# Who makes the low parts of a Strassen weight form: VectorE in place of GpSimd, with new orders on three queues

## The chip, the cores and the metric

The kernel runs on one core of a Trainium2 chip. The metric is the device time of one execution in microseconds. Before the change three runs took 591.26, 591.37 and 592.24 us (median 591.37).

## The reference, cut to what matters

Inputs are q, k, v of 2 batches, 8 heads, 768 positions and 64 dimensions, and two pairs of weights w_in (512 x 2048) and w_out (2048 x 512), all float32. The computation is a decayed linear attention and two feed-forward layers behind it:

```
state = gamma_h * state + k_t v_t^T ;  y_t = scale * q_t state         (per head, over 768 steps)
x  = y as 1536 tokens x 512
h1 = x @ w_in1 ;  g1 = max(h1,0) + log1p(exp(-|h1|)) ;  x2 = g1 @ w_out1
h2 = x2 @ w_in2 ; g2 = h2 * clip(h2+3, 0, 6) / 6     ;  out = g2 @ w_out2
```

## The kernel before, in words

Every float32 matrix product runs as three TensorE passes (`three_passes`, L876 to L878) in a rounded format: a value is split into a rounded high part and a low part (value minus high part), and hi*hi, hi*lo and lo*hi are summed in PSUM. So each operand needs somebody to round it (ScalarE, mostly) and somebody to subtract (VectorE, "DVE").

The 1536 tokens are three tiles of 512. Tile 0 of a layer goes block by block (16 blocks of 128 hidden columns): `to_hidden` makes a block's h, ScalarE and VectorE apply the activation and split it (`step`, `finish`, `split_g`), `to_model` multiplies it by w_out. In layer 0 the attention's chunks 5 to 11 are woven into the first seven of these blocks. Tiles 1 and 2 are multiplied by w_in together with Strassen's scheme in Winograd's form, in eight rounds per layer: seven products (P0 to P6, six matmuls each) in place of eight. This needs

- forms of x: raw_b (tile 1), raw_c (tile 2) and four sums of them, `raw_t`, made by GpSimd in `combine_x` (L426 to L431), rounded by ScalarE (`round_form`, L531) and subtracted by VectorE (`rest_of_form`, L686);
- forms of w_in per round: seven blocks of 256 columns, four of which are sums. GpSimd makes the sums in `combine_w` (L441 to L446), ScalarE rounds (`round_w` L511 and L512, `round_w_sums` L517), and GpSimd subtracts to get the low parts (L449 on 512 columns, L452 on 256, L455 on 1024); the last of them raises `form_w_ready`, for which P0 of that round waits. The forms lie in two sets that alternate by round;
- VectorE's sums of products (`sum_products`, L737), from which come the four hidden blocks of a round: k = 0 and 1 belong to tile 1, k = 2 and 3 to tile 2. Tile 1's are multiplied by w_out in the round itself, tile 2's wait in `g_c` until the rounds are over. ScalarE's `copy_p1` (L568) copies P0 out of PSUM. Products rotate through four PSUM banks, so each waits until the product four before it has been read.

A round on TensorE is, before: P0 to P2, `to_model` of the block before (12 matmuls), P3 to P6, `to_model` of this round's block k = 0.

Each engine has one queue, written out by hand, and works strictly in that order. SyncE ("SP") issues all loads: a form load waits for `form_w_ready` of the round before, and a w_out load for the split of the one before. Weights land in two staging slots of `stage`.

Of the kernel before, what the change touches and what calls it, by code (L numbers as in the profile page):

```python
# [88 lines left out]
def retention_ffn_kernel(nc, qk_in, kv_in, weights_in, table_in, out):  # L89

    with ExitStack() as ctx:
# [17 lines left out]
        with ExitStack() as att:  # L109
            probs_lead = [sb(f"probs_lead{i}", [P, H * C], at=att) for i in range(2)]  # L110
            lead_in = [(sb(f"qk_lead{i}", [P, 2 * HW], at=att), sb(f"kv_lead{i}", [P, 2 * HW], at=att))
                       for i in range(FIRST)]
            ring_in = [(sb(f"qk{i}", [P, 2 * HW], at=att), sb(f"kv{i}", [P, 2 * HW], at=att)) for i in range(2)]
            q_dec = [sb(f"q_dec{i}", [P, PAIRS, C], at=att) for i in range(2)]
            k_dec = [sb(f"k_dec{i}", [P, H, D], at=att) for i in range(2)]
            probs_ring = sb("probs", [P, H * C], at=att)
            state = [sb(f"state{i}", [P, PAIRS, 2, D], at=att) for i in range(2)]
            table = sb("table", [P, T_WIDTH], at=att)
            sb("gap", [P, 500 + KC * TB], at=att)
            aged = sb("aged", [P, PAIRS, 2 * D], at=att)  # L120
# [69 lines left out]

        mask_landed = sem("mask_landed")
# [23 lines left out]
        form_w_ready = sem("form_w_ready")  # L215
        t_ready = sem("t_ready")
# [188 lines left out]
        def _(pool):  # L405
# [11 lines left out]
            def combine_x(layer):  # L417
                if layer == 0:
                    pool.wait_ge(x_hi_ready, CHUNKS)
                else:  # L420
                    pool.wait_ge(acc_free, NTB * KC)
                    pool.wait_ge(acted, layer * UNITS)
                b1, b2 = raw_b[:, first_k, :], raw_b[:, last_k, :]
                c1, c2 = raw_c[:, first_k, :], raw_c[:, last_k, :]
                t1, t2, t3, t4 = raw_t
                pool.tensor_tensor(t1, c1, b1, ALU.subtract).then_inc(t_ready, 1)  # L426
                pool.wait_ge(t_ready, 4 * layer + 1)
                pool.tensor_tensor(t2, c2, t1, ALU.subtract).then_inc(t_ready, 1)
                pool.tensor_tensor(t3, c2, c1, ALU.subtract).then_inc(t_ready, 1)
                pool.wait_ge(t_ready, 4 * layer + 2)  # L430
                pool.tensor_tensor(t4, t2, b2, ALU.subtract).then_inc(t_ready, 1)  # L431

            def combine_w(layer, p):
                job = form_job(layer, p)
                n = layer * ROUNDS + p
                a11, a12, a21, a22 = (staged(job)[:, i * FORM:(i + 1) * FORM] for i in range(4))
                s1, s2, s3, s4 = (sums[:, i, :] for i in range(4))
                pool.wait_ge(w_landed[job % 2], w_count(job))
                if n:
                    pool.wait_ge(form_w_ready, n)  # L440
                pool.tensor_tensor(s1, a21, a22, ALU.add).then_inc(sums_ready, 1)  # L441
                pool.tensor_tensor(s3, a11, a21, ALU.subtract)
                pool.wait_ge(sums_ready, 3 * n + 1)
# [4 lines left out]
                hi, lo = form_slot(p, 0, 2)  # L448
                pool.tensor_tensor(lo, staged(job)[:, 0:2 * FORM], hi, ALU.subtract)  # L449
                pool.wait_ge(form_w_hi_ready, 3 * n + 2)  # L450
                hi, lo = form_slot(p, 2, 3)
                pool.tensor_tensor(lo, a22, hi, ALU.subtract)  # L452
                pool.wait_ge(form_w_hi_ready, 3 * n + 3)
                hi, lo = form_slot(p, 3, 7)
                pool.tensor_tensor(lo, sums[:, :, :].rearrange("p s n -> p (s n)"), hi, ALU.subtract  # L455
                                   ).then_inc(form_w_ready, 1)
# [18 lines left out]
            for layer in range(LAYERS):  # L475
                combine_x(layer)
                for p in range(ROUNDS):
                    combine_w(layer, p)
# [3 lines left out]
        def _(act):  # L482
# [43 lines left out]
            def round_form(layer, i):  # L526
                if i == 0:
                    act.wait_ge(*((acc_free, NTB * KC) if layer else (x_hi_ready, CHUNKS)))
                if 2 <= i < 6:
                    act.wait_ge(t_ready, 4 * layer + (2, 3, 4, 1)[i - 2])  # L530
                act.activation(forms[i][0][:, :, :], form_source[i], ACT.Copy).then_inc(form_x_hi_ready, 1)  # L531

            def activate(layer, n, h):
                u = unit(layer, n)
                to = lin[:, n % 2, :]
# [9 lines left out]
            def step(layer, f):  # L545
                act.wait_ge(hidden_done, layer * NF + f + 1)
                if f >= 2:
                    act.wait_ge(g_ready, use(layer, 0, f - 2) + 1)
                elif layer:
                    act.wait_ge(acted, unit(layer, f - 2) + 1)  # L550
                activate(layer, f, hidden[f % 2])

            def round_step(layer, p, k):

                act.wait_ge(combined, products(layer, p, (1, 4, 6, 7)[k]))
                if k >= 2:
                    act.wait_ge(g_ready, use(layer, 1, 2 * p + k - 2) + 1)
                elif p:
                    act.wait_ge(acted, round_unit(layer, p, k - 2) + 1)
                else:  # L560
                    act.wait_ge(g_ready, use(layer, 0, NF - 2 + k) + 1)
                activate(layer, NF + 4 * p + k, unit_input(p, k))
# [28 lines left out]
            for layer in range(LAYERS):  # L591
# [42 lines left out]
        def _(dve):  # L634
# [8 lines left out]
            def split_out_lo(layer, tile, p):  # L643
# [5 lines left out]
                last.then_inc(w_ready, 1)  # L649

# [32 lines left out]

            def rest_of_form(layer, i):
# [4 lines left out]
            def finish(layer, n, h, to):  # L689
                dve.wait_ge(lin_ready, unit(layer, n) + 1)  # L690
                if layer == 0:
                    dve.scalar_tensor_tensor(out=to, in0=h, scalar=0.0, in1=lin[:, n % 2, :],
                                             op0=ALU.max, op1=ALU.add).then_inc(acted, 1)
                else:
                    dve.scalar_tensor_tensor(out=to, in0=lin[:, n % 2, :], scalar=6.0, in1=h,
# [22 lines left out]
            def finish_b(layer, p, k):  # L718
                n = NF + 4 * p + k
                finish(layer, n, unit_input(p, k), lin[:, n % 2, :])  # L720

            def split_b(layer, p, k):
                split_g(layer, 1, 2 * p + k, lin[:, k, :], round_unit(layer, p, k) + 1)


            def finish_c(layer, p, k):
                finish(layer, NF + 4 * p + k, unit_input(p, k), g_c[:, 2 * p + 3 - k, :])
# [16 lines left out]
            def strassen_round(layer, p):  # L744
# [4 lines left out]
                finish_b(layer, p, 0)  # L749
                split_b(layer, p, 0)  # L750
                if p == 0 and layer == 0:
                    evacuate_a()
                if last:
                    split_out_lo(layer, 2, 0)
                else:
                    split_out_lo(layer, 1, p + 1)
                sum_products(layer, p, 3, u3(p), product(p, 3), u2(p), ALU.add, 2)
                sum_products(layer, p, 4, c21(p), u3(p), product(p, 4), ALU.subtract, 3)
                sum_products(layer, p, 5, u2(p), product(p, 5), u2(p), ALU.add, None)
                sum_products(layer, p, None, u3(p), product(p, 5), u3(p), ALU.add, None)  # L760
                finish_b(layer, p, 1)
                sum_products(layer, p, 6, u2(p), product(p, 6), u2(p), ALU.add, 5)
                split_b(layer, p, 1)
                finish_c(layer, p, 2)
                if last:
                    split_c(layer, 0)
                finish_c(layer, p, 3)
# [20 lines left out]
            for layer in range(LAYERS):  # L788
                for f in range(NF - 2):
# [28 lines left out]
        def _(pe):  # L818
            def score(g):
# [138 lines left out]
            for layer in range(LAYERS):  # L958
# [11 lines left out]
                for p in range(ROUNDS):  # L970
                    for i in range(3):
# [5 lines left out]
                    for i in range(3, PRODUCTS):  # L977
# [42 lines left out]
```

## Time and profile before

| quantity | value |
|---|---|
| median of three runs | 591.37 us |
| profiled execution, its own time | 590.37 us |
| its span (first to last instruction) | 588.3 us |
| granted TensorE clock over the span | 0.994 |
| TensorE matmul busy | 563.1 us, 96% |
| VectorE busy | 424.8 us, 72% |
| ScalarE busy | 268.7 us, 46% |
| GpSimd busy | 186.6 us, 32% |

"Busy" is the time in which the engine had an instruction under way. Matmul records overlap one another, so the distance between the starts of two matmuls tells the pace, and "idle before" in brackets tells which instruction an engine waited for. PE is TensorE, DVE VectorE, ACT ScalarE, POOL GpSimd.

### The profile page before, as it was taken

The page shows a single profiled execution, that of the slowest core. Times are in us where ns is not written, and L with a number is a line of the kernel's source. Part 1 is how long each engine was busy: PE and PEld are TensorE (multiplying, and loading weights), DVE is VectorE, ACT ScalarE, POOL GpSimd, SP SyncE. Part 2 cuts the span into 40 slices and gives each one's busy share as a digit, 9 for nine tenths or more (in the row PEclk, how much of TensorE's full clock was granted, in tenths as well). Part 3 has the DMA queues.
Part 4 walks back from the last instruction along what each step waited for, and adds up shares of the span by engine and source line. Part 5 has one row for each costly group of instructions (what it writes and reads, how often), then busy time and mean ns, then how long its engine had stood idle before and what let it go on. Part 6 is the DMA issues. An engine that isn't in the chain of part 4 may idle for free.

```text
span 588.3 us, 7493 instructions
## 1 busy us (share of the span) xinstructions
PE 563.1 (96%) x2784; PEld 460.7 (78%) x2784; DVE 424.8 (72%) x598; ACT 268.7 (46%) x435; POOL 186.6 (32%) x152
## 2 busy tenths in 40 slices
PE   8999999799999889989799989999999999999997
PEld 7888888588777667768688868888788888888886
DVE  3766464778777877777766695577789998887663
ACT  1254243468576556666622423345454444434121
POOL 3804323306553445340000060003656655510000
PEclk9999999799999999999999999999999999999999
DMA  8664441222312222111232423323224222221521
GB/s 315 245 215 158 178 150 49 72 71 71 83 61 73 71 72 71 62 36 49 71 100 81 143 72 108 99 80 93 87 71 144 71 72 71 72 72 37 178 72 71
DMA packets 24899, 58.42 MB, mean 99 GB/s; under 512 B 2080, under 2 KB 2080, under 8 KB 24864
## 3 DMA queue, kind: packets, MB, share of 16 engines
q1 hardware_dynamic: 24864, 57.95, 29.8%
q8 instruction: 22, 0.36, 0.3%
q14 instruction: 13, 0.11, 0.1%
HBM read 54.79 MB, written 3.15 MB: 98 GB/s over the span
## 4 chain that ended last, share of the span: by engine, by line
PE 71%; DVE 14%; ACT 8%; issue 4%; DMA 1%; SPq 1%; DVEq 0%; ACTq 0%
PE psum L876 22%; PE psum L877 21%; PE psum L878 21%; DVE g_lo L707 3%; DVE sums_h L737 3%; ACT lin L541 3%; ACT lin L539 2%; ACT lin L537 2%; PE psum L870 2%; PE psum L830 2%; PE psum L859 2%; DVE g_hi L705 1%; PE psum L846 1%; DMA qk_lead<-qk_in 1%; DVE w_out L648 1%
## 5 line engine op out<-in xcount | busy, mean ns | idle before, releaser
L876 PE MATMUL psum<-g_hi,w_out 128*128 128x512 f32 x384 | 152.1, 396 | 12.0 <-DVE g_lo L707 12.0
L877 PE MATMUL psum<-g_lo,w_out 128*128 128x512 f32 x384 | 149.8, 390 | 0.0
L878 PE MATMUL psum<-g_hi,w_out 128*128 128x512 f32 x384 | 149.6, 390 | 0.0
L876 PEld LDWEIGHTS psum<-g_hi,w_out 128*128 128x128 f32 x384 | 72.2, 188 | 33.4 <-DVE g_lo L707 17.7
L876 PE MATMUL psum<-form_hi,w_in 128*128 128x512 f32 x224 | 87.4, 390 | 1.5 <-DVE form_lo L686 1.5
L877 PE MATMUL psum<-form_lo,w_in 128*128 128x512 f32 x224 | 87.2, 389 | 0.0
L878 PE MATMUL psum<-form_hi,w_in 128*128 128x512 f32 x224 | 87.1, 389 | 0.0
L878 PEld LDWEIGHTS psum<-g_hi,w_out 128*128 128x128 f32 x384 | 72.2, 188 | 15.3
L877 PEld LDWEIGHTS psum<-g_lo,w_out 128*128 128x128 f32 x384 | 72.3, 188 | 14.5
L737 DVE TENSOR_TENSOR sums_h<-psum,sums_h 128x512 f32<-128x512 f32 x96 | 63.6, 684 | 12.4 <-PE psum L878 12.4
L441 POOL TENSOR_TENSOR sums<-stage 128x256 f32<-128x256 f32 x16 | 12.4, 778 | 142.6 <-DMA stage<-weights_in 142.6
L876 PE MATMUL psum<-x_hi,w_in 128*128 128x512 f32 x128 | 52.1, 407 | 5.8 <-DVE w_out L641 5.8
L501 ACT ACTIVATE w_out<-stage 128x512 fp32r<-128x512 f32 x64 | 36.4, 622 | 40.9 <-DMA stage<-weights_in 40.9
L543 ACT ACTIVATE lin<-sums_h,three 128x512 f32<-128x512 f32 x32 | 23.2, 726 | 66.1 <-DVE sums_h L737 49.8
L877 PE MATMUL psum<-x_lo,w_in 128*128 128x512 f32 x128 | 50.9, 397 | 0.0
L878 PE MATMUL psum<-x_hi,w_in 128*128 128x512 f32 x128 | 50.9, 397 | 0.0
L876 PEld LDWEIGHTS psum<-form_hi,w_in 128*128 128x128 f32 x224 | 42.0, 188 | 11.1 <-DVE form_lo L686 2.3
L877 PEld LDWEIGHTS psum<-form_lo,w_in 128*128 128x128 f32 x224 | 42.1, 188 | 8.7
L878 PEld LDWEIGHTS psum<-form_hi,w_in 128*128 128x128 f32 x224 | 42.0, 188 | 8.7
L455 POOL TENSOR_TENSOR w_in<-sums,w_in 128x1024 fp32r<-128x1024 f32 x16 | 40.8, 2548 | 13.8 <-ACT w_in L517 13.8
L648 DVE TENSOR_TENSOR w_out<-stage,w_out 128x512 fp32r<-128x512 f32 x64 | 42.4, 704 | 3.2 <-ACT w_out L501 3.2
L707 DVE TENSOR_TENSOR g_lo<-lin,g_hi 128x512 fp32r<-128x512 f32 x32 | 40.5, 1265 | 1.1
(88 smaller groups left out, 835.0 us busy)
## 6 DMA issues: line engine op xcount, KB each, us to landing
stage<-weights_in SPq DMA_DIRECT2D x80, 512.0 KB, 3.8
qk<-qk_in SPq DMA_DIRECT2D x16, 256.0 KB, 3.2
kv<-kv_in SPq DMA_DIRECT2D x6, 512.0 KB, 3.8
qk_lead<-qk_in SPq DMA_DIRECT2D x8, 256.0 KB, 6.6
kv_lead<-kv_in SPq DMA_DIRECT2D x4, 512.0 KB, 8.3
out_t<-raw_b SPq DMA_DIRECT2D x8, 256.0 KB, 4.8
out_t<-g_c SPq DMA_DIRECT2D x4, 256.0 KB, 2.1
table<-table_in SPq DMA_DIRECT2D x1, 518.0 KB, 6.2
```

The costliest lines, as they stand in the source:

```text
L441: pool.tensor_tensor(s1, a21, a22, ALU.add).then_inc(sums_ready, 1)
L455: pool.tensor_tensor(lo, sums[:, :, :].rearrange("p s n -> p (s n)"), hi, ALU.subtract).then_inc(form_w_ready, 1)
L501: last = act.activation(out_slot(u)[0], staged(job)[:, i * DM:(i + 1) * DM], ACT.Copy)
L537: act.activation(to, h, ACT.Abs).then_inc(lin_link, 1)
L541: act.activation(to, to, ACT.Ln, bias=one[:, 0:1]).then_inc(lin_ready, 1)
L543: act.activation(to, h, ACT.Relu, bias=three[:, 0:1]).then_inc(lin_ready, 1)
L648: last = dve.tensor_tensor(lo, staged(job)[:, i * DM:(i + 1) * DM], hi, ALU.subtract)
L707: dve.tensor_tensor(lo, source, hi, ALU.subtract).then_inc(g_ready, 1)
L737: dve.tensor_tensor(to, a, b, op).then_inc(combined, 1)
L876: pe.matmul(to, w[0], x[0], start=start, stop=False)
L877: pe.matmul(to, w[0], x[1], start=False, stop=False)
L878: return pe.matmul(to, w[1], x[0], start=False, stop=stop)
```

## The change

Six edits. (1) The three low-part subtractions of w_in's forms leave GpSimd and become `rest_of_w` on VectorE: for round 0 ahead of `split_out_lo(1, 0)`, for round p + 1 behind `split_b(p, 1)` in round p. (2) The sums of x leave GpSimd: in layer 0 VectorE makes three of them chunk by chunk while the attention runs, from PSUM (`chunk_of_sums`), and the fourth after block 9 (`fourth_sum`); in layer 1 one each after blocks 4, 5 and 6. TensorE's scores of chunks 9, 10 and 11 wait for the sums of the chunk before. (3) TensorE's round becomes P0 to P4, `to_model` of the block before, P5 and P6, `to_model` of block k = 0. (4) The block k = 3 of a round is activated and finished in the next round, behind `copy_p1` on ScalarE and behind the sums of P1 and P2 on VectorE. (5) The linear part of tile 2's blocks is written straight into `g_c` in place of the two `lin` buffers, so blocks k = 2 and 3 no longer wait for `g_ready`. (6) VectorE's and ScalarE's queues in a round are reordered as shown. A padding tensor in the attention's part of SBUF is resized so that the sums may be written there early.

```diff
 # GpSimd
-            def combine_x(layer): ...
 # combine_w
-                pool.wait_ge(form_w_hi_ready, 3 * n + 1)
-                pool.tensor_tensor(lo, staged(job)[:, 0:2 * FORM], hi, ALU.subtract)
-                pool.wait_ge(form_w_hi_ready, 3 * n + 2)
-                pool.tensor_tensor(lo, a22, hi, ALU.subtract)
-                pool.wait_ge(form_w_hi_ready, 3 * n + 3)
-                pool.tensor_tensor(lo, sums..., hi, ALU.subtract).then_inc(form_w_ready, 1)
 # ScalarE, round p
                     copy_p1(layer, p)
+                    if p:
+                        round_step(layer, p - 1, 3)
+                    round_step(layer, p, 0)
                     if not last:
                         round_w(layer, p + 1)
-                    round_step(layer, p, 0)
+                        round_w_sums(layer, p + 1)
                     if p == 0:
                         evacuate(layer, 0)
                     if last:
                         split_out_hi(layer, 2, 0)
                     else:
-                        round_w_sums(layer, p + 1)
                         split_out_hi(layer, 1, p + 1)
-                    for k in range(1, 4):
-                        round_step(layer, p, k)
+                    round_step(layer, p, 1)
+                    round_step(layer, p, 2)
+                round_step(layer, ROUNDS - 1, 3)
 # VectorE, new
+            def rest_of_w(layer, p):
+                for first, last, raw, hi_count in ((0, 2, staged(job)[:, 0:2 * FORM], 1),
+                                                   (2, 3, staged(job)[:, 3 * FORM:4 * FORM], 2),
+                                                   (3, 7, sums[:, :, :].rearrange("p s n -> p (s n)"), 3)):
+                    dve.wait_ge(form_w_hi_ready, 3 * n + hi_count)
+                    hi, lo = form_slot(p, first, last)
+                    done = dve.tensor_tensor(lo, raw, hi, ALU.subtract)
+                done.then_inc(form_w_ready, 1)
+            def chunk_of_sums(g):
+                dve.wait_ge(x_hi_ready, g + 1)
+                difference(t1, c[:, first_k, :], raw_b[:, first_k, tokens]).then_inc(t_link, 1)
+                dve.wait_ge(t_link, n + 1)
+                difference(t2, c[:, last_k, :], t1)
+                difference(t3, c[:, last_k, :], raw_c[:, first_k, tokens]).then_inc(t_ready, 1)
 # VectorE, strassen_round, new order
                 S1: c11 ; S2: u2
+                if p:
+                    round_finish(layer, p - 1, 3)
+                round_finish(layer, p, 0)
                 split_b(layer, p, 0)
                 S3: u3 ; S4: c21
                 if p == 0 and layer == 0:
                     evacuate_a()
                 S5: u2 += P5 ; S5b: u3 += P5
+                round_finish(layer, p, 1)
                 S6: u2 += P6
                 split_b(layer, p, 1)
                 if last:
                     split_out_lo(layer, 2, 0)
+                    split_c(layer, 0)
                 else:
+                    rest_of_w(layer, p + 1)
                     split_out_lo(layer, 1, p + 1)
+                round_finish(layer, p, 2)
 # VectorE, main loop
+                    if layer == 0 and 2 * FIRST <= g < CHUNKS:
+                        chunk_of_sums(g)
                     step(layer, f + 2)
+                    if layer and 2 <= f < 5:
+                        sum_of_x(layer, f - 2)
+                    if f == NF - 2 - PRODUCTS:
+                        fourth_sum(layer)
...
+                rest_of_w(layer, 0)
                 split_out_lo(layer, 1, 0)
 # TensorE
+                    if g > 2 * FIRST:
+                        pe.wait_ge(t_ready, g - 2 * FIRST)
...
-                    for i in range(3):
+                    for i in range(5):
                         to_product(layer, p, i)
                     to_model(...)
-                    for i in range(3, PRODUCTS):
+                    for i in range(5, PRODUCTS):
                         to_product(layer, p, i)
```

`S1` to `S6` are names given here to the calls of `sum_products`; `if p` marks all rounds but the first, `last` the eighth.

## Rows read from the trace of the kernel before

**Rows 1.** Waits of TensorE: who, for whom, us in total, times, longest.

```profile
PE psum L876 <- DVE g_lo L707: 12.0, 12, 3.3
PE psum L876 <- DVE w_out L641: 5.8, 3, 3.5
PE psum L876 <- DVE form_lo L686: 1.5, 2, 0.8
```

**Rows 2.** Timeline, end of the attention, GpSimd and VectorE: start, us, engine, line.

```profile
98.20 2.40 POOL L426 TENSOR_TENSOR sums_h<-g_c,raw_b 128x1024 f32<-128x1024 f32 x1 [18.04 <-ACT g_c L524]
...
105.98 2.79 POOL L431 TENSOR_TENSOR sums_h<-sums_h,raw_b 128x1024 f32<-128x1024 f32 x1
...
106.50 2.83 DVE L641 TENSOR_TENSOR w_out<-stage,w_out 128x512 fp32r<-128x512 f32 x1
```

**Rows 3.** Timeline of TensorE behind that: first and last of 15 matmuls.

```profile
109.38 0.80 PE L876 MATMUL psum<-x_hi,w_in 128*128 128x512 f32 x1 [3.52 <-DVE w_out L641]
...
115.49 0.40 PE L878 MATMUL psum<-g_hi,w_out 128*128 128x512 f32 x1
```

**Rows 4.** Stretch 105.5 to 117: length, busy us per engine, PEclk, DMA share, GB/s.

```profile
105.50:117.00 11.50, 7.98 (x23) 6.05 (x22) 7.93 (x9) 3.71 (x7) 3.28 (x2) 0.70 0.27 91
```

**Rows 5.** TensorE in layer 1: two starts of P3, one round of 66 matmuls apart.

```profile
455.83 0.39 PE L876 MATMUL psum<-form_hi,w_in 128*128 128x512 f32 x1
...
470.79 0.39 PE L876 MATMUL psum<-form_hi,w_in 128*128 128x512 f32 x1
```

**Rows 6.** A product's last matmul, and the VectorE sum that waited for it.

```profile
467.85 0.39 PE L878 MATMUL psum<-form_hi,w_in 128*128 128x512 f32 x1
...
468.27 0.69 DVE L737 TENSOR_TENSOR sums_h<-psum,sums_h 128x512 f32<-128x512 f32 x1 [0.42 <-PE psum L878]
```

**Rows 7.** VectorE at the end of layer 0's rounds, GpSimd silent.

```profile
282.03 0.69 DVE L692 SCALAR_TENSOR_TENSOR lin<-sums_h,lin 128x512 f32<-128x512 f32 x1 [0.92 <-ACT lin L541]
282.64 0.68 DVE L737 TENSOR_TENSOR sums_h<-psum,sums_h 128x512 f32<-128x512 f32 x1
283.24 0.42 DVE L705 CAST g_hi<-lin 128x512 fp32r<-128x512 f32 x1
283.69 0.69 DVE L707 TENSOR_TENSOR g_lo<-lin,g_hi 128x512 fp32r<-128x512 f32 x1
```

**Rows 8.** TensorE released by the last of these.

```profile
284.43 0.50 PE L876 MATMUL psum<-g_hi,w_out 128*128 128x512 f32 x1 [3.34 <-DVE g_lo L707]
...
284.77 0.40 PE L877 MATMUL psum<-g_lo,w_out 128*128 128x512 f32 x1
```

**Rows 9.** VectorE: a 1024-column low part, and what follows it.

```profile
111.04 1.22 DVE L686 TENSOR_TENSOR form_lo<-raw_b,form_hi 128x1024 fp32r<-128x1024 f32 x1
112.17 0.69 DVE L639 TENSOR_TENSOR w_in<-stage,w_in 128x512 fp32r<-128x512 f32 x1
```

**Rows 10.** Timeline, layer 0 ahead of the first product.

```profile
145.24 1.50 DVE L705 CAST g_hi<-lin 128x512 fp32r<-128x512 f32 x1
...
148.65 0.50 PE L876 MATMUL psum<-form_hi,w_in 128*128 128x512 f32 x1 [0.81 <-DVE form_lo L686]
```

**Rows 11.** ScalarE: two activations of hidden blocks back to back, first instruction of each.

```profile
265.40 0.63 ACT L537 ACTIVATE lin<-sums_h 128x512 f32<-128x512 f32 x1 [4.62 <-DVE sums_h L737]
...
267.36 0.62 ACT L537 ACTIVATE lin<-sums_h 128x512 f32<-128x512 f32 x1
```

**Rows 12.** GpSimd, sums of one round: first and last of four.

```profile
180.70 0.74 POOL L441 TENSOR_TENSOR sums<-stage 128x256 f32<-128x256 f32 x1 [4.02 <-DMA stage<-weights_in]
...
183.37 0.85 POOL L446 TENSOR_TENSOR sums<-stage,sums 128x256 f32<-128x256 f32 x1
```

**Rows 13.** Attention, chunk 9 to 10: ScalarE rounds x, TensorE's next scores, VectorE.

```profile
78.82 0.60 ACT L524 ACTIVATE g_c<-psum 128x512 f32<-128x512 f32 x1 [0.80 <-PE psum L870]
...
81.65 1.16 PE L830 MATMUL psum<-qk 64*128 64x128 f32 x16
...
81.83 0.43 DVE L705 CAST g_hi<-lin 128x512 fp32r<-128x512 f32 x1 [3.09 <-PE psum L878]
```

More of the change, by code:

```diff
@@ L118, in retention_ffn_kernel @@
             table = sb("table", [P, T_WIDTH], at=att)
-            sb("gap", [P, 500 + KC * TB], at=att)
+            sb("gap", [P, 5616], at=att)
             aged = sb("aged", [P, PAIRS, 2 * D], at=att)
@@ L189, in unit_input, with linear @@
             return (c11(p), c21(p), u3(p), u2(p))[k]
+        def linear(p, k):
+            return lin[:, k, :] if k < 2 else g_c[:, 2 * p + 3 - k, :]
         mask_landed = sem("mask_landed")
@@ L215, in retention_ffn_kernel @@
         form_w_ready = sem("form_w_ready")
+        t_link = sem("t_link")
         t_ready = sem("t_ready")
@@ L415, in decay_q @@
                     pool.tensor_tensor(q_dec[g % 2][:, :, :], q_t(g), q_decay, ALU.mult).then_inc(q_dec_ready, 1)
[L417 to L431, printed above, removed]
             def combine_w(layer, p):
@@ L475, in _ @@
             for layer in range(LAYERS):
-                combine_x(layer)
                 for p in range(ROUNDS):
@@ L528, in round_form, with activate @@
                     act.wait_ge(*((acc_free, NTB * KC) if layer else (x_hi_ready, CHUNKS)))
-                if 2 <= i < 6:
-                    act.wait_ge(t_ready, 4 * layer + (2, 3, 4, 1)[i - 2])
+                if i == 2:
+                    act.wait_ge(t_ready, (layer + 1) * (FIRST + 1))
                 act.activation(forms[i][0][:, :, :], form_source[i], ACT.Copy).then_inc(form_x_hi_ready, 1)
-            def activate(layer, n, h):
-                u = unit(layer, n)
-                to = lin[:, n % 2, :]
+            def activate(layer, n, h, to):
                 if layer == 0:
@@ L549, in step @@
                 elif layer:
-                    act.wait_ge(acted, unit(layer, f - 2) + 1)
-                activate(layer, f, hidden[f % 2])
+                    act.wait_ge(g_ready, use(layer - 1, 1, NF - 2 + f) + 1)
+                activate(layer, f, hidden[f % 2], lin[:, f % 2, :])
             def round_step(layer, p, k):
                 act.wait_ge(combined, products(layer, p, (1, 4, 6, 7)[k]))
-                if k >= 2:
+                if k < 2:
                     act.wait_ge(g_ready, use(layer, 1, 2 * p + k - 2) + 1)
[L558 to L562, printed above, removed]
+                activate(layer, NF + 4 * p + k, unit_input(p, k), linear(p, k))
             def copy_p1(layer, p):
@@ L649, in split_out_lo @@
                 last.then_inc(w_ready, 1)
+            def rest_of_w(layer, p):
+                job = form_job(layer, p)
+                n = layer * ROUNDS + p
+                for first, last, raw, hi_count in ((0, 2, staged(job)[:, 0:2 * FORM], 1),
[5 more added lines that the diff above has]
+                done.then_inc(form_w_ready, 1)
             def mask_scores(g):
@@ L682, in rest_of_x, with difference, fourth_sum, sum_of_x @@
                                   x_hi[:, :, tokens], ALU.subtract).then_inc(x_ready, 1)
+            def difference(to, a, b):
+                return dve.tensor_tensor(to, a, b, ALU.subtract)
+            def chunk_of_sums(g):
+                n = g - 2 * FIRST
+                tokens = slice(n * C, (n + 1) * C)
+                c = y(g).rearrange("p (a i) -> p a i", a=PAIRS)
+                t1, t2, t3, _ = (t[:, :, tokens] for t in raw_t)
+                dve.wait_ge(x_hi_ready, g + 1)
[3 more added lines that the diff above has]
+                difference(t3, c[:, last_k, :], raw_c[:, first_k, tokens]).then_inc(t_ready, 1)
+            def fourth_sum(layer):
+                dve.wait_ge(t_ready, layer * (FIRST + 1) + FIRST)
+                difference(raw_t[3], raw_t[1], raw_b[:, last_k, :]).then_inc(t_ready, 1)
+            def sum_of_x(layer, i):
+                if i == 0:
+                    dve.wait_ge(acc_free, NTB * KC)
+                    difference(raw_t[0], raw_c[:, first_k, :], raw_b[:, first_k, :]).then_inc(t_ready, 1)
+                elif i == 1:
+                    dve.wait_ge(t_ready, layer * (FIRST + 1) + 1)
+                    difference(raw_t[1], raw_c[:, last_k, :], raw_t[0]).then_inc(t_ready, 1)
+                else:
+                    difference(raw_t[2], raw_c[:, last_k, :], raw_c[:, first_k, :]).then_inc(t_ready, 2)
             def rest_of_form(layer, i):
@@ L687, in rest_of_form, with finish @@
                                   ).then_inc(form_x_ready, 1)
-            def finish(layer, n, h, to):
+            def finish(layer, n, h, at):
                 dve.wait_ge(lin_ready, unit(layer, n) + 1)
                 if layer == 0:
-                    dve.scalar_tensor_tensor(out=to, in0=h, scalar=0.0, in1=lin[:, n % 2, :],
+                    dve.scalar_tensor_tensor(out=at, in0=h, scalar=0.0, in1=at,
                                              op0=ALU.max, op1=ALU.add).then_inc(acted, 1)
                 else:
-                    dve.scalar_tensor_tensor(out=to, in0=lin[:, n % 2, :], scalar=6.0, in1=h,
+                    dve.scalar_tensor_tensor(out=at, in0=at, scalar=6.0, in1=h,
                                              op0=ALU.min, op1=ALU.mult).then_inc(acted, 1)
@@ L716, in step, with round_finish @@
                 split_g(layer, 0, f, lin[:, f % 2, :], unit(layer, f) + 1)
-            def finish_b(layer, p, k):
-                n = NF + 4 * p + k
-                finish(layer, n, unit_input(p, k), lin[:, n % 2, :])
+            def round_finish(layer, p, k):
+                finish(layer, NF + 4 * p + k, unit_input(p, k), linear(p, k))
             def split_b(layer, p, k):
-                split_g(layer, 1, 2 * p + k, lin[:, k, :], round_unit(layer, p, k) + 1)
-            def finish_c(layer, p, k):
-                finish(layer, NF + 4 * p + k, unit_input(p, k), g_c[:, 2 * p + 3 - k, :])
+                split_g(layer, 1, 2 * p + k, linear(p, k), round_unit(layer, p, k) + 1)
             def split_c(layer, f):
@@ L748, in strassen_round @@
                 sum_products(layer, p, 2, u2(p), product(p, 2), u2(p), ALU.add, None)
-                finish_b(layer, p, 0)
+                if p:
+                    round_finish(layer, p - 1, 3)
+                round_finish(layer, p, 0)
                 split_b(layer, p, 0)
+                sum_products(layer, p, 3, u3(p), product(p, 3), u2(p), ALU.add, 2)
+                sum_products(layer, p, 4, c21(p), u3(p), product(p, 4), ALU.subtract, 3)
                 if p == 0 and layer == 0:
                     evacuate_a()
+                sum_products(layer, p, 5, u2(p), product(p, 5), u2(p), ALU.add, None)
+                sum_products(layer, p, None, u3(p), product(p, 5), u3(p), ALU.add, None)
+                round_finish(layer, p, 1)
+                sum_products(layer, p, 6, u2(p), product(p, 6), u2(p), ALU.add, 5)
+                split_b(layer, p, 1)
                 if last:
                     split_out_lo(layer, 2, 0)
+                    split_c(layer, 0)
                 else:
+                    rest_of_w(layer, p + 1)
                     split_out_lo(layer, 1, p + 1)
[L757 to L764, printed above, removed]
+                round_finish(layer, p, 2)
                 if last:
-                    split_c(layer, 0)
-                finish_c(layer, p, 3)
+                    round_finish(layer, p, 3)
             for t in state:
```

5 lines of the change are left out of this document (removed).

## Prediction, made before the changed kernel was run

> **What bounds the kernel now.** I read the page's busy shares first: TensorE has work under way 96% of the span, so only its waits and its pace can give time. The waits of TensorE come next. Three releasers carry nearly all [rows 1]: g_lo at L707 12.0 us in 12 waits, w_out at L641 5.8 us in 3, form_lo at L686 1.5 us in 2. All are VectorE results. In the timeline the 12 lie in layer 0's rounds, and none in layer 1's: L711, which makes g_lo there, is no releaser in the list, and a round of layer 1 has its 66 matmuls in 470.79 - 455.83 = 14.96 us [rows 5], that is 0.2267 us from start to start, TensorE's best pace here.
>
> A wait costs more than its idle time. A matmul's record is 0.39 long at a pace of 0.227, so 0.16 of the gap is counted as busy; and the second matmul behind a wait starts 284.77 - 284.43 = 0.34 later in place of 0.23 [rows 8]. So a wait costs idle + 0.27.
>
> What makes VectorE late in two of the three places is seen in the timeline at the attention's end: GpSimd's four sums of x run from 98.20 to 108.8, and VectorE's subtraction of 512 columns takes 2.83 us beside them [rows 2], against 0.69 where GpSimd is silent [rows 9]. TensorE then waits 3.52 us, and its next 14 steps take 115.49 - 109.38 = 6.11 us in place of 3.17 [rows 3]: the granted clock is 0.70 in that stretch [rows 4], a mixture of the 1.2 and 2.4 GHz levels.
>
> **What the change removes.** (a) w_out waits: 5.8 + 3 x 0.27 = 6.6 us, and 6.11 - 3.17 - 0.11 (the second matmul's, counted already) = 2.8 us of slow clock: 9.4 us. They go if the sums of x on VectorE are hidden. In the attention they are: VectorE sits idle 3.09 us between a block's finish and its split, waiting for TensorE [rows 13]. ScalarE has rounded chunk 9 at 79.42, and three differences of 256 columns, at no more than 0.60 each (the step of a 512-column one, worked out below) plus 0.1 for their own link, end by 81.3, ahead of the next scores at 81.65 [rows 13]. Should this cover go, each of the three score waits costs what the sums are late, plus 0.27. The whole sums later (1.13 each) fall into blocks of 24 matmuls, 5.44 us, in which VectorE has one split of weights, one step, and from block 9 on one form (2 x 0.60 + 0.61 + 0.45 + 0.61 + 1.13 = 4.0 us, by the steps below); the fourth sum makes a single block 5.1. I cost them at nothing.
>
> (b) All of layer 0's waits in the rounds: 12.0 + 12 x 0.27 = 15.2 us. The new order splits k = 0 ahead of S3, long before `to_model` asks for it.
>
> (c) The two waits ahead of the first product, 1.5 + 2 x 0.27 = 2.0 us; they come back larger, below. Removed in all: 9.4 + 15.2 + 2.0 = 26.6 us.
>
> **What it adds: P0 of each round waits for `rest_of_w`.** In VectorE's queue `rest_of_w(p + 1)` stands behind S6 and `split_b(p, 1)`, and these wait for P5 and P6, which TensorE now runs last. VectorE's work after P5 is one chain in queue order. Steps from start to start, GpSimd silent: finish 0.61, S6 0.60, cast 0.45 [rows 7]; released TensorE starts 0.05 after a low part ends (283.69 + 0.69 to 284.43) [rows 7, 8]; a product's last matmul starts 0.42 before the sum that waits for it [rows 6]; 1024 columns take 1.22 and leave 1.13 to the next start [rows 9]. S5 and S5b are like S6, 0.60 each. g_lo and the 512-column low part are like the finish, 0.61 each.
>
> The 256-column low part from SBUF has no row. By the line through 512 (0.60) and 1024 (1.13) it is 0.34; from below a quarter of 1.13, 0.28; from above 0.60. I take 0.34, since the two rows that make the line are the same operation. The Trainium skill, "VectorE: DVE Perf Modes", section "The TRN2 errata", gives (N + 151) / 0.96 ns for a float32 tensor_tensor, 0.42 us at 256 columns; with the overlap of 0.09 that would be 0.33, and the sum the same.
>
> Chain: 0.42 + S5 0.60 + S5b 0.60 + finish 0.61 + S6 0.60 + cast 0.45 + g_lo 0.61 + lows 0.61 + 0.34 + 1.22 + 0.05 = 6.11 us from the last matmul of P5 to the start of the next P0. On TensorE there lie between them only P6 (6 matmuls) and `to_model` (12): 19 steps x 0.2267 = 4.31 us. So P0 is 1.80 late, and 0.11 more with its second matmul: **1.91 us per round**, in layer 1 too, where there was no wait. S6's own wait isn't the later one: P6 is done 1.36 after P5, S6's turn comes at 1.81.
>
> What else could start that chain later? Counted from the start of P0, S5 can start at 10.65 + 0.42 = 11.07 (P5's last matmul is the 48th). Before it VectorE has S1 to S4, two finishes and a split, of which S1 starts with P1's end at 2.9 and S2 at 4.3; then finish, finish (not before ScalarE's 6.0, next), cast, g_lo, S3 and S4 end near 9, and near 10 if each step that reads two SBUF operands waits for one of GpSimd's sums of 0.74 to 0.85 us [rows 12]. ScalarE in layer 0: block k = 3 of the round before, then k = 0 after S1, 1.96 us each [rows 11], end at 6.0. The next forms' load is issued when `form_w_ready` rises, about time 0; GpSimd starts 4.0 later and its four sums end 3.5 later [rows 12], 7.5. ScalarE then rounds the sums and w_out, twice 1024 columns at 0.60 per 512 [rows 13], to 9.9, takes k = 1 (1.96) to 11.9; VectorE's finish of it has its turn at 12.27. So ScalarE is 0.4 from being late, and the period is VectorE's, 14.96 + 1.91.
>
> Rounds 1 to 6 of layer 0 and all seven passages of layer 1: 13 x 1.91 = 24.8 us.
>
> Round 0 of layer 0 is longer. `to_model` of tile 0's last block ends at 9.29 + 0.42 = 9.71, ScalarE copies its fourth bank (0.60) to 10.3, rounds w_out (2 x 0.60) to 11.5, activates k = 1 to 13.4; then finish, S6, cast, g_lo and the lows, 4.44, and P0 starts at 17.9 + 0.11: 3.0 us late.
>
> Behind the last round nothing is late: without `rest_of_w`, g_lo ends 11.07 + 2 x 0.60 + 0.61 + 0.60 + 0.45 + 0.69 = 14.62, before TensorE's 14.96; that takes the 3.34 us wait away [rows 8], which is one of the 12.
>
> Ahead of the first product `rest_of_w(0)` stands behind the last form's low part. The cast at 145.24 took 1.50 beside GpSimd's low part [rows 10]; it becomes 0.43, so 1.07 is won. Lows of 0.61 + 0.34 + 1.22, less the 0.09 overlap, 2.08, are added: the wait goes from 0.81 [rows 10] to 1.82, with 0.27 to 2.1 us. The same in layer 1: 2 x 2.1 = 4.2 us.
>
> What GpSimd no longer does is worth nothing beyond what VectorE no longer loses beside it: its sums are ready 7 us before `rest_of_w` has its turn.
>
> **The sum.** Added 24.8 + 3.0 + 4.2 = 32.0; removed 26.6; net +5.4. On the profiled execution's own 590.37 (span 588.3) that is 595.8; the median of the runs lies 1.0 above it, so 596.8 us.
>
> **Rivals.**
>
> *Not slower: VectorE's steps close up.* Place: the chain behind P5. A further 512 columns cost 1.13 - 0.60 = 0.53, so up to 0.08 per step could hide when nothing but issue lies between. Six 512-column steps at 0.53 (the cast's 0.45 stays) and 0.28 for the 256 make the chain 5.6, the wait 1.4; 13 x 0.51 for the rounds, 0.4 for round 0 and 0.3 for the heads are 7.3 less: 589.5. It decides below 1.5 us per round (32.0 - 26.6 = 5.4 is 13 x 0.41). Against it: S6 to cast, which wait for nothing, stand 0.60 apart [rows 7].
>
> *ScalarE or GpSimd sets layer 0's period.* If the sums take 4.8 in place of 3.5 (VectorE holds GpSimd up as it is held up [rows 2]), k = 1 is ready at 13.2, not 11.9: 0.9 late in six rounds, 602. For it: only 0.4 of slack. Against: the 3.5 of rows 12 was itself measured in a round, with VectorE at work beside it.
>
> *The clock falls again.* The 3.52 us wait was followed by the slow stretch [rows 3, 4], the one of 3.34 by none [rows 8]. Round 0's wait, near 2.9 idle, and the two heads could each cost 2.8: 600 with one, 605 with three. The Trainium skill, "TensorE: Matmul & The Clock Gate", section "Why this matters for your kernels", wants idle gaps between bursts of matmuls kept short, or the array falls back to its lower clock; rows 3 agree, rows 8 show a wait almost as long that cost nothing.
>
> *The waits of the attention stay* (the change doesn't do what it says): the sums on VectorE make scores or splits late by as much as GpSimd did. +9.4: 606. Against it: the idle 3.09 [rows 13].
>
> **How the numbers follow.** Forecast 0.60 (own range 593 to 600), steps closing up 0.14, ScalarE or GpSimd 0.13, clock 0.08, attention 0.05. The 256-column bounds alone move the wait by -0.06 to +0.26 a round, 595 to 600. A range of 590.5 to 603 leaves out the first rival's lower part and the dearest cases of the clock and the attention. What a measurement of this kernel can tell from no change is 0.2%, 1.2 us: 590.2 to 592.6. Faster 0.11 (0.09 of the first rival, 0.02 of the forecast's tail), same 0.10 (0.04 of the one, 0.06 of the other), slower 0.79.
>
> **What would show it.** TensorE's waits: a new releaser, VectorE's `rest_of_w` line on w_in, some 16 waits of 1.6 to 2.9 us idle, 7 in each layer's rounds and one ahead of each first product; L641 and L707 gone from the list; rounds of 16.9 us in both layers; no granted clock under 1 between 105 and 117; GpSimd's first sum of weights 4 us behind each `rest_of_w`. The prediction is wrong if rounds of layer 1 keep 15 us, or if rounds of layer 0 exceed 17.5.

## The result, and the profile after

The changed kernel takes 598.77 us (median of 4 runs, 598.03 to 600.76), the kernel before 591.38 us beside it (591.26 to 592.24). The ratio is 1.0127, 95% interval 1.0099 to 1.0155: slower by 1.3%, and the whole interval lies above 1. The forecast was 596.8 us, range 590.5 to 603.

The profiled execution took 598.17 us, 7.8 more than the one before; its span is 596.4, 8.1 more. First the engines' busy times, from the page:

```profile
PE 560.8 (94%) x2784; PEld 459.6 (77%) x2784; DVE 425.7 (71%) x663; ACT 269.4 (45%) x435; POOL 91.9 (15%) x96
```

GpSimd's busy time has halved, VectorE's total is as before (the 35.8 us of L634 and the sums of x are paid by steps that became shorter: the 32 that make layer 0's g_lo from `lin` took 1265 ns each and now take 728, without GpSimd's low parts beside them), and TensorE has the same 2784 matmuls. Nothing in this line tells why the kernel is slower. The waits of TensorE do (who, for whom, us in total, times, longest):

```profile
PE psum L899 <- DVE w_in L634: 29.4, 16, 3.4
```

The three releasers of [rows 1] are gone, all of them, and one has taken their place: L634 is the subtraction in `rest_of_w`. Sixteen waits: one ahead of each layer's first product and seven in each layer's rounds. By stretch (length, busy us per engine, granted clock, DMA share, GB/s; 98 to 117 is the attention's end, 161.6 to 180.1 round 1 of layer 0, 447.1 to 531.7 five rounds of layer 1):

```profile
98.00:117.00 19.00, 19.00 (x85) 15.73 (x84) 14.52 (x23) 11.92 (x19) 0.00 (x0) 1.00 0.23 76
...
161.60:180.10 18.50, 16.87 (x67) 13.45 (x67) 12.93 (x21) 11.26 (x18) 2.87 (x4) 0.91 0.18 58
...
447.10:531.70 84.60, 76.44 (x330) 61.57 (x330) 68.72 (x101) 31.56 (x50) 18.42 (x20) 1.00 0.23 75
```

The attention's end is now free of waits and at full clock, where [rows 4] had 0.70. Five rounds of layer 1 take 84.6 us, 16.92 each, against 14.96 before [rows 5].

One of these rounds, on VectorE (timeline: start, us, line, output and inputs). It is the chain of the prediction, in order: S5 with S5b, finish of k = 1, S6, cast, g_lo, the lows of 512 and 256 columns, the low of 1024:

```profile
458.37 1.29 DVE L748 TENSOR_TENSOR sums_h<-psum,sums_h 128x512 f32<-128x512 f32 x2 [0.53 <-PE psum L901]
459.57 0.68 DVE L710 SCALAR_TENSOR_TENSOR lin<-lin,sums_h 128x512 f32<-128x512 f32 x1
460.17 0.68 DVE L748 TENSOR_TENSOR sums_h<-psum,sums_h 128x512 f32<-128x512 f32 x1
460.77 0.41 DVE L724 TENSOR_SCALAR g_hi<-lin 128x512 fp32r<-128x512 f32 x1
461.22 0.69 DVE L726 SCALAR_TENSOR_TENSOR g_lo<-lin,g_hi 128x512 fp32r<-128x512 f32 x1
461.83 1.02 DVE L634 TENSOR_TENSOR w_in<-stage,w_in 128x512 fp32r<-128x512 f32 x2
462.76 1.22 DVE L634 TENSOR_TENSOR w_in<-sums,w_in 128x1024 fp32r<-128x1024 f32 x1
```

and on TensorE the last matmul of `to_model`, the next P0 and its second matmul:

```profile
462.02 0.39 PE L901 MATMUL psum<-g_hi,w_out 128*128 128x512 f32 x1
464.04 0.50 PE L899 MATMUL psum<-form_hi,w_in 128*128 128x512 f32 x1 [1.63 <-DVE w_in L634]
464.37 0.39 PE L900 MATMUL psum<-form_lo,w_in 128*128 128x512 f32 x1
```

VectorE waits for P5 (the 0.53 in brackets), then works without a pause from 458.37 to 463.98, and P0 starts 0.06 later. TensorE was through at 462.02: P0 starts 2.02 after that in place of 0.23, and the next matmul 0.33 after P0. 1.79 + 0.11 = 1.90 us; so it is in 12 of the 14 passages from round to round.

### The profile page after: what moved, and what is told of

It reads as the page before. It is cut to its first block, busy times and chain, and to the rows that moved or that the text cites. A ratio compares the mean times of both kernels' runs of the same rounds, so it can differ in the third digit from the quotient of the medians.

```text
span 596.4 us, 7472 instructions
## 1 busy us (share of the span) xinstructions
PE 560.8 (94%) x2784; PEld 459.6 (77%) x2784; DVE 425.7 (71%) x663; ACT 269.4 (45%) x435; POOL 91.9 (15%) x96
## 4 chain that ended last, share of the span: by engine, by line
PE 76%; DVE 13%; DMA 4%; issue 2%; ACT 2%; SPq 1%; POOL 1%; DVEq 0%; ACTq 0%
PE psum L899 24%; PE psum L901 23%; PE psum L900 23%; DVE w_in L634 6%; DVE sums_h L748 3%; DMA qk<-qk_in 2%; DMA stage<-weights_in 2%; PE psum L893 2%; PE psum L853 1%; PE psum L882 1%; PE psum L869 1%; DVE g_lo L726 1%; DVE g_lo L722 1%; SPq L318 1%; DVE g_hi L720 0%
## 5 line engine op out<-in xcount | busy, mean ns | idle before, releaser
L899 PE MATMUL psum<-form_hi,w_in 128*128 128x512 f32 x224 | 89.8, 401 | 29.4 <-DVE w_in L634 29.4
L901 PE MATMUL psum<-form_hi,w_in 128*128 128x512 f32 x224 | 87.9, 392 | 0.0
L899 PE MATMUL psum<-x_hi,w_in 128*128 128x512 f32 x128 | 50.8, 397 | 0.0
L901 PE MATMUL psum<-x_hi,w_in 128*128 128x512 f32 x128 | 49.9, 390 | 0.0
L540 ACT ACTIVATE sums_h<-psum 128x512 f32<-128x512 f32 x16 | 9.6, 598 | 77.8 <-PE psum L901 77.8
L623 DVE TENSOR_TENSOR w_out<-stage,w_out 128x512 fp32r<-128x512 f32 x64 | 41.2, 684 | 0.8 <-ACT w_out L479 0.8
L468 ACT ACTIVATE w_in<-stage 128x512 fp32r<-128x512 f32 x32 | 20.0, 624 | 30.2 <-DMA stage<-weights_in 30.2
L519 ACT ACTIVATE lin<-psum,three 128x512 f32<-128x512 f32 x16 | 11.1, 691 | 46.9 <-PE psum L901 46.9
```

The costliest lines, as they stand in the source:

```text
L468: act.activation(in_slot(f)[0], staged(job)[:, 0:DM], ACT.Copy)
L519: act.activation(to, h, ACT.Relu, bias=three[:, 0:1]).then_inc(lin_ready, 1)
L540: act.activation(u2(p), product(p, 0), ACT.Copy).then_inc(p1_ready, 1)
L623: last = dve.tensor_tensor(lo, staged(job)[:, i * DM:(i + 1) * DM], hi, ALU.subtract)
L899: pe.matmul(to, w[0], x[0], start=start, stop=False)
L901: return pe.matmul(to, w[1], x[0], start=False, stop=stop)
```

## The experiments

Two theories were to be told apart. Mine: P0 is late because `rest_of_w` stands in VectorE's queue behind what waits for P5 and P6. Against it: VectorE has too much to do wherever the lows stand, or the groups of 5 and 2 are what makes it late. Times below stand beside the kernel before on the same chip: 591.33 us (588.54 to 593.62, 7 runs) for the first four, 590.88 (588.15 to 593.65, 11 runs) for the last four. The changed kernel's 598.77 stands beside its own 591.38.

**lows_early: the same subtractions, earlier in the queue.**

```diff
+                if not last:
+                    rest_of_w(layer, p + 1)
                 S5: u2 += P5
...
                 else:
-                    rest_of_w(layer, p + 1)
                     split_out_lo(layer, 1, p + 1)
```

> The changed kernel with rest_of_w(p + 1) ahead of S5 in VectorE's queue, all else as changed. Theory (P0 is late because rest_of_w stands in the chain behind P5): the 14 waits inside the rounds (together 11.4 + 5.2 + 11.4 + 2.9 = 30.9 us in the changed kernel's trace) go, the two ahead of the first products (2.1 us each) stay, rounds of 15.0 us in both layers: 598.2 - 30.9 = about 567 us. Rival (VectorE has too much to do in a round wherever the lows stand): the lateness moves to the next thing that waits for VectorE, P2 or P3 or to_model, rounds stay near 16.9 and the time above 590.

Measured: 567.63 us (566.38 to 569.73), ratio to before 0.960, interval 0.956 to 0.964. TensorE's waits:

```profile
PE psum L900 <- DVE w_in L634: 3.8, 2, 1.9
```

The 14 are gone; the two ahead of the first products are left. VectorE in a round of layer 1:

```profile
437.31 1.02 DVE L634 TENSOR_TENSOR w_in<-stage,w_in 128x512 fp32r<-128x512 f32 x2
438.25 1.22 DVE L634 TENSOR_TENSOR w_in<-sums,w_in 128x1024 fp32r<-128x1024 f32 x1
439.72 1.29 DVE L748 TENSOR_TENSOR sums_h<-psum,sums_h 128x512 f32<-128x512 f32 x2 [0.25 <-PE psum L902]
```

The lows now fill the time in which VectorE had waited for P5, and it still waits 0.25 for it. Same instructions, same engine, 31 us less: the place in the queue is the cause, and VectorE's load is not.

**groups_3_4: TensorE's products grouped as before.**

```diff
-                    for i in range(5):
+                    for i in range(3):
...
-                    for i in range(5, PRODUCTS):
+                    for i in range(3, PRODUCTS):
```

> The changed kernel with TensorE's products again in groups of 3 and 4, VectorE's and ScalarE's queues as changed. Theory: P6 and one to_model are all that TensorE has behind P5 in either grouping, so every round still waits about 1.9 us for rest_of_w: 596 to 599 us, rounds of 16.9. Rival (the groups of 5 and 2 are what makes VectorE late): rounds near 15, about 570 us.

Measured: 601.41 us (600.90 to 603.84), ratio 1.0179, interval 1.0139 to 1.0219. It is slower than before as the theory wants, though above its 596 to 599. The waits, and one of layer 0's with ScalarE's late release ahead of it (VectorE's finish of k = 1, then P0):

```profile
PE psum L899 <- DVE w_in L634: 31.3, 16, 3.3
```

```profile
192.50 0.69 DVE L707 SCALAR_TENSOR_TENSOR lin<-sums_h,lin 128x512 f32<-128x512 f32 x1 [0.16 <-ACT lin L517]
```

```profile
196.99 0.50 PE L899 MATMUL psum<-form_hi,w_in 128*128 128x512 f32 x1 [1.89 <-DVE w_in L634]
```

The same 16 waits, so the grouping is not the cause. Those in layer 0 are 0.26 longer (1.89 idle in place of 1.63), since P4 ends later in this grouping and k = 1 leaves ScalarE after VectorE's turn. That is the 0.4 us of slack that the prediction gave to ScalarE, used up. Idle time is 1.9 us more in all than in the changed kernel (31.3 against 29.4), and this trace has two stretches of slow steps, some 1.6 us each (the last section shows one), where the changed kernel's has one.

**lows_on_pool: edit 1 undone, the rest kept.** The three subtractions return to the end of `combine_w`, both calls of `rest_of_w` go.

```diff
+                pool.wait_ge(form_w_hi_ready, 3 * n + 1)
+                pool.tensor_tensor(lo, staged(job)[:, 0:2 * FORM], hi, ALU.subtract)
...
+                pool.tensor_tensor(lo, sums..., hi, ALU.subtract).then_inc(form_w_ready, 1)
...
-                    rest_of_w(layer, p + 1)
```

> The changed kernel with the low parts of w_in's forms back on GpSimd at the end of combine_w; sums of x, orders and groups as changed. Theory: GpSimd's sums end about 8 us into a round and its lows by 13, ahead of the next P0 at 15, so the 14 waits go (-30.9 us); VectorE is held up beside GpSimd, but the split for to_model has slack in the new order: 566 to 575 us. Rival (the new order itself costs, whoever makes the lows): above 590. Second rival (GpSimd's lows hold VectorE up as much as in the kernel before): rounds of 17 in layer 0 and 15 in layer 1, about 582.

Measured: 564.44 us (564.16 to 564.84), ratio 0.9546, interval 0.9514 to 0.9579. No wait is left in any round; the only one behind the start is

```profile
PE psum L907 <- DVE form_lo L711: 1.4, 2, 0.7
```

which is [rows 1]'s third line, as before. The collision with GpSimd is back and costs nothing. In a round of layer 0, GpSimd's last low, VectorE's cast (1.42, against 0.42 in [rows 7]) and g_lo (1.11 against 0.69), and the next P0:

```profile
198.05 2.87 POOL L444 TENSOR_TENSOR w_in<-sums,w_in 128x1024 fp32r<-128x1024 f32 x1
```

```profile
196.07 1.42 DVE L730 CAST g_hi<-lin 128x512 fp32r<-128x512 f32 x1
197.53 1.11 DVE L732 TENSOR_TENSOR g_lo<-lin,g_hi 128x512 fp32r<-128x512 f32 x1
```

```profile
202.34 0.39 PE L907 MATMUL psum<-form_hi,w_in 128*128 128x512 f32 x1
```

GpSimd is done at 200.92, 1.4 us ahead of P0. g_lo for k = 0 is ready at 198.64, and `to_model` needs it 12.2 us into a round that began at 187.38, at 199.6. So the other edits together are worth 27 us, and edit 1, with the lows where it puts them, turns this into a loss of 7.

**sums_only: edit 2 alone, on the kernel before.** `combine_x` goes, `chunk_of_sums`, `fourth_sum` and `sum_of_x` come, with the scores' wait and the resized padding.

> The kernel before with edit 2 alone: VectorE makes the sums of x, all of a round as before. By the prediction's term (a): 9.4 us less, no w_out wait behind the attention, granted clock 1 there: 591.4 - 9.4 = 582 us. Rival (the sums only move the wait to the scores or the splits): 590 or more.

Measured: 583.65 us (582.57 to 583.90), ratio 0.9867, interval 0.9826 to 0.9909: 7.7 less, 1.7 short of 9.4. The w_out waits are gone and the clock at the attention's end is 1.00, but it fell at another place, behind the one long wait at the end of layer 0's rounds (a stretch of TensorE's clock, then the wait):

```profile
98.00:117.00 19.00, 19.00 (x95) 15.68 (x92) 13.54 (x21) 11.89 (x20) 0.00 (x0) 1.00 0.24 79
279.00:283.00 4.00, 3.95 (x10) 3.13 (x11) 2.32 (x4) 3.07 (x6) 0.00 (x0) 0.57 0.00 0
```

```profile
279.05 0.50 PE L897 MATMUL psum<-g_hi,w_out 128*128 128x512 f32 x1 [3.37 <-DVE g_lo L720]
```

The same wait, 3.34 us, had no slow steps behind it in the kernel before [rows 8]. Eight steps at 0.39 to 0.43 in place of 0.23 make 1.5 us, about what is missing. The 12 waits of layer 0's rounds stay, so edit 2 is not what removes them:

```profile
PE psum L897 <- DVE g_lo L720: 12.2, 12, 3.4
```

**round0_k1_first: why the first passages are longer.** In the changed kernel they wait 3.64 and 2.89 us, not 1.90.

```diff
-                    else:
+                    elif p:
                         split_out_hi(layer, 1, p + 1)
                     round_step(layer, p, 1)
+                    if p == 0:
+                        split_out_hi(layer, 1, 1)
                     round_step(layer, p, 2)
```

> The changed kernel, in round 0 of each layer ScalarE activates k = 1 before it rounds the next w_out. Theory (the first passages wait 3.6 and 2.9 us, not 3.0 and 1.9, since ScalarE copies the four banks and rounds w_out ahead of k = 1): the rounding is 1.0 us ahead of k = 1, so the waits fall to about 3.0 and 1.9, all others stay 1.9: some 1.6 us less, 3 if the clock no longer falls behind the first. Rival (the first passages are late for GpSimd's sums alone): both unchanged.

Measured: 597.07 us, one run, so the waits tell more than the time. The first passages:

```profile
160.82 0.50 PE L901 MATMUL psum<-form_hi,w_in 128*128 128x512 f32 x1 [2.56 <-DVE w_in L636]
...
427.44 0.50 PE L901 MATMUL psum<-form_hi,w_in 128*128 128x512 f32 x1 [2.05 <-DVE w_in L636]
```

With 0.27 each they are 2.8 and 2.3: 0.8 and 0.6 less, not the 1.0 that the rounding takes, so the theory holds for most of it. In layer 0 the finish of k = 1 (L709) no longer waits for ScalarE, and 0.9 us over the usual 1.9 are still there. They are VectorE's own: it subtracts tile 0's four banks (`evacuate_a`, L755) ahead of S5, without a pause before or after, and S5 starts 12.11 us into a round that began at 143.05, against 11.26 in the round shown above (458.37, begun at 447.11):

```profile
152.76 2.48 DVE L755 TENSOR_TENSOR x_lo<-psum,x_hi 128x512 fp32r<-128x512 f32 x4
155.16 1.28 DVE L750 TENSOR_TENSOR sums_h<-psum,sums_h 128x512 f32<-128x512 f32 x2
156.35 0.68 DVE L709 SCALAR_TENSOR_TENSOR lin<-sums_h,lin 128x512 f32<-128x512 f32 x1
```

In layer 1 GpSimd's sums let ScalarE go on 9.16 us into a round that began at 410.15, 0.46 later than in the changed kernel's trace (8.70), and that takes back the rest of the 1.0:

```profile
419.31 1.06 ACT L495 ACTIVATE w_in<-sums 128x1024 fp32r<-128x1024 f32 x1 [3.27 <-POOL sums L435]
```

**pool_groups_3_4: lows_on_pool with the products in groups of 3 and 4** (the diff of groups_3_4).

> The lows on GpSimd as in lows_on_pool, and the products again in groups of 3 and 4. Theory (layer 0's old waits went because VectorE now splits k = 0 ahead of S3, not through the groups): no wait in the rounds either way, 564 to 566 us. Rival (the groups of 5 and 2 removed them): waits of 0.4 to 1.1 us for g_lo in layer 0's rounds are back, 570 to 576 us.

Measured: 564.62 us (564.29 to 565.91), ratio 0.9558, interval 0.9528 to 0.9588, and TensorE's waits are those of lows_on_pool:

```profile
PE psum L907 <- DVE form_lo L711: 1.4, 2, 0.7
```

So with the lows on GpSimd edit 3 is worth nothing (with them on VectorE the old grouping was 2.6 us slower, groups_3_4). Edit 2 alone leaves layer 0's old waits (sums_only), so they went through the order of the queues: edits 4 to 6, not taken one by one.

**lows_on_pool_again and pool_forms_each: the last two waits.**

> The kernel lows_on_pool once more, so that pool_forms_each has it beside it: 564.4 us, within its own spread of 564.2 to 564.8.

> lows_on_pool, and each first product waits only for its own form of x, not P0 for all seven. The two waits left inside the kernel (0.9 + 0.8 us with their second matmul 0.1 each, for the last form's low part) go: 564.4 - 1.9 = 562.5 us. Rival (P0 is then held by form_w_ready, from GpSimd): unchanged.

```diff
-                if p == 0 and i == 0:
-                    pe.wait_ge(form_x_ready, (layer + 1) * PRODUCTS)
+                if p == 0:
+                    pe.wait_ge(form_x_ready, layer * PRODUCTS + i + 1)
```

Measured: 564.36 us (564.30 to 566.02) and 562.62 us (562.20 to 565.51, ratio to before 0.9537, interval 0.9506 to 0.9569). No wait for VectorE or GpSimd is left behind the attention's first chunks in the second one's trace. The medians are 1.7 apart, near the 1.9 expected; the two spreads overlap, so of the size the times alone say little: two of the six runs of pool_forms_each took 565.2 and 565.5 us at full clock, and why is open. By its median it is the fastest version here.

## Why the prediction was right, point by point

**The chain, 1.91 us a round: right.** 12 of 14 passages measure 1.90. Every step came out within 0.02 of its row: finish 0.60, S6 0.60, cast 0.45, g_lo 0.61, and 461.83 to 462.76 for the 512 and 256 columns together, 0.93 against 0.95. The size without a row, 256 columns at 0.34, is thereby 0.32 or 0.33; ahead of layer 1's first product, where it has a row of its own, the record is 0.42 long and the next instruction starts 0.33 after it, the two figures that the prediction set beside its own 0.34. lows_early shows that the reason is the right one.

**Removed, 26.6 us: right.** No wait of [rows 1] is left. For (a), sums_only gives 7.7 of 9.4, with 1.5 of the rest in the clock. That VectorE's idle time hides the sums in the attention is seen in the changed kernel: ScalarE has rounded chunk 9 at 79.23, and the three differences run here, the last ending at 80.47, ahead of the next split, for which VectorE still waits 0.57 where it had waited 3.09 [rows 13]:

```profile
79.26 0.42 DVE L671 TENSOR_TENSOR sums_h<-psum,raw_b 128x256 f32<-128x256 f32 x1 [1.70 <-ACT g_c L502]
79.72 0.42 DVE L671 TENSOR_TENSOR sums_h<-psum,sums_h 128x256 f32<-128x256 f32 x1
80.06 0.41 DVE L671 TENSOR_TENSOR sums_h<-psum,g_c 128x256 f32<-128x256 f32 x1
...
81.64 0.43 DVE L720 CAST g_hi<-lin 128x512 fp32r<-128x512 f32 x1 [0.57 <-PE psum L901]
```

**The heads, 2.1 us each: right.** Both are 1.90 idle and 2.13 in all.

**Behind the last round nothing late: right.** There is no wait between 264.9 and the end of layer 0.

**Round 0: mis-sized.** The prediction had 3.0 us in layer 0 and counted layer 1's first passage with the others at 1.91; they measure 3.53 + 0.11 = 3.64 and 2.78 + 0.11 = 2.89. ScalarE in layer 1's round 0, which began at 412.36 (sums of w_in, four banks, w_out, k = 1), and the finish that waited for it:

```profile
421.06 1.06 ACT L495 ACTIVATE w_in<-sums 128x1024 fp32r<-128x1024 f32 x1 [3.05 <-POOL sums L435]
422.02 2.04 ACT L553 ACTIVATE raw_b<-psum 128x512 f32<-128x512 f32 x4
423.93 1.17 ACT L479 ACTIVATE w_out<-stage 128x512 fp32r<-128x512 f32 x2
424.97 0.74 ACT L519 ACTIVATE lin<-sums_h,three 128x512 f32<-128x512 f32 x1
```

```profile
425.74 0.69 DVE L710 SCALAR_TENSOR_TENSOR lin<-lin,sums_h 128x512 f32<-128x512 f32 x1 [0.90 <-ACT lin L519]
```

Two things were off. Layer 1 copies its four banks in round 0 as layer 0 does, and the prediction overlooked that. And GpSimd's sums end 8.7 us into this round, not 7.5. The larger part of that is their start, 4.75 us into the round, when their load has landed, where the prediction had 4.0 from the single round of [rows 12]; the four then take 3.9 us in place of 3.5. First and last of the four:

```profile
417.11 0.74 POOL L430 TENSOR_TENSOR sums<-stage 128x256 f32<-128x256 f32 x1 [14.14 <-DMA stage<-weights_in]
...
419.95 1.07 POOL L435 TENSOR_TENSOR sums<-stage,sums 128x256 f32<-128x256 f32 x1
```

Why the load landed later is open; the loads of the next two rounds landed 4.2 and 4.9 us after their issue.

In layer 0 ScalarE comes to the banks only behind the sums of w_in and then copies all four, 2.04 us, where the prediction had only the fourth left to copy. And a step is missing from the prediction's chain: VectorE's subtraction of these banks ahead of S5, so that S5 starts at 155.24, 12.3 us into a round that began at 142.94, not 11.07:

```profile
152.85 2.47 DVE L753 TENSOR_TENSOR x_lo<-psum,x_hi 128x512 fp32r<-128x512 f32 x4
...
157.04 0.69 DVE L707 SCALAR_TENSOR_TENSOR lin<-sums_h,lin 128x512 f32<-128x512 f32 x1 [0.52 <-ACT lin L517]
```

ScalarE's k = 1 was later still, by the 0.52 in brackets, so the missing step did not add to the time: that was luck, and round0_k1_first, where k = 1 comes earlier, shows the step. Together round 0 is 1.6 us more than the prediction had. The rival in which ScalarE or GpSimd is late in all of layer 0's rounds came only here, where ScalarE has the copies as well.

**The clock: a rival that came in part.** It was given 0.08 and 2.8 us. Behind layer 0's first passage, 3.37 us idle, the steps are 0.43 apart for a while (first and last of eight):

```profile
162.39 0.63 PE L899 MATMUL psum<-form_hi,w_in 128*128 128x512 f32 x1
...
165.38 0.52 PE L900 MATMUL psum<-form_lo,w_in 128*128 128x512 f32 x1
```

That is 1.5 us in the profiled run, whose clock over the span is 0.997. The four runs of the changed kernel part by the clock: 598.03 and 598.17 us at 0.997, 599.37 and 600.76 at 0.994 (groups_3_4, with two such stretches in its trace, has 0.994 too), so none of the four was free of slow steps. The prediction had the rival from the Trainium skill, "TensorE: Matmul & The Clock Gate", section "Why this matters for your kernels", on keeping idle gaps short; the trace agrees here, with slow steps behind 3.37 us idle, though other waits do not go by length (the last section). A chance of 0.08 was too little.

**The sum.** 12 x 1.90 + 3.64 + 2.89 + 2 x 2.13 + 1.5 = 35.1 added, for 32.0 forecast; less 26.6 that is +8.5, and the profiled executions differ by 7.8 (their spans by 8.1); the few tenths between are not traced. The forecast of +5.4 was too low by round 0 (1.6) and the clock (1.5).

**The rivals.** VectorE's steps do not close up: 0.60 from start to start in the chain. ScalarE and GpSimd don't set layer 0's period: 16.9, as in layer 1. The attention's waits did not stay.

## What to carry to other kernels

In a queue that is worked strictly in order, what a step costs is decided by what stands ahead of it: the same 2.1 us of subtractions cost 1.9 us a round behind the wait for P5 and nothing ahead of it. When work moves to another engine, walk that engine's queue from the last thing it must wait for to the result that somebody else waits for, and hold this against the work that the waiting engine has left in that time. An engine that is slow and in others' way, as GpSimd here, may still be the right place if its result has slack: lows_on_pool has no wait in any round. Nor has lows_early; the 3.2 us that it is slower lie ahead of the first products, where its two waits are 3.8 us against 1.4, and in slow steps (two of its four runs have a clock of 0.997, those of lows_on_pool 0.999 or 1.000).

## What the runs showed of the hardware that was not expected

TensorE's clock does not follow the length of a wait alone. Slow steps (0.43 from start to start, the 1.2 GHz level) came behind waits of 3.52 us [rows 3] and 3.37 us (changed kernel, sums_only), and none behind one of 3.34 us [rows 8]. In lows_early they came behind a wait of only 1.90 us, ahead of layer 1's first product, and not at once:

```profile
396.98 0.47 PE L900 MATMUL psum<-form_hi,w_in 128*128 128x512 f32 x1 [1.90 <-DVE w_in L634]
...
398.44 0.63 PE L900 MATMUL psum<-form_hi,w_in 128*128 128x512 f32 x1
```

The changed kernel has a wait of the same length at the same place without slow steps. One execution can show both: in groups_3_4 none came behind a wait of 3.27 us, and the clock stayed at 1.00 for the whole round; a round later they came 1.5 us behind one of 1.89.

```profile
161.05 0.50 PE L899 MATMUL psum<-form_hi,w_in 128*128 128x512 f32 x1 [3.27 <-DVE w_in L634]
...
178.23 0.50 PE L899 MATMUL psum<-form_hi,w_in 128*128 128x512 f32 x1 [1.89 <-DVE w_in L634]
...
179.72 0.60 PE L899 MATMUL psum<-form_hi,w_in 128*128 128x512 f32 x1
```

In round0_k1_first they came behind 2.05 us and not behind 2.56. Each stretch cost 1.5 to 2.8 us beyond the wait before it. What decides whether it comes is not shown by these runs.
